# Decayed k turned by VectorE and 32x32 DMA moves, masked q split in another way, in a fused attention and mixer kernel

**Profiler page.** One profiled execution on the slowest core, in us unless ns is written; L12 is line 12 of the kernel. 1 busy time (PEld: TensorE's weight loads), 2 busy tenths in 40 slices (PEclk: granted clock), 3 DMA queues, 4 the chain that ended last, 5 costly groups with the idle time before them and its releaser, 6 DMA issues.

```text
span 723.5 us, 12712 instructions
## 1 busy us (share of the span) xinstructions
PE 718.9 (99%) x4230; PEld 676.7 (94%) x4230; DVE 473.0 (65%) x1245; ACT 325.4 (45%) x899; POOL 200.3 (28%) x354
## 2 busy tenths in 40 slices
PE   9999999999999999999999999999999999999998
PEld 7999999999999999999999999998888888888898
DVE  7988888875988875888884412347474655647361
ACT  6876544433544442544443331337353543527160
POOL 4876564333343332334432440210000000000000
PEclk9999999999999999999999999999999999999999
DMA  9965535542435544343531323012120111120201
GB/s 204 234 149 92 85 58 113 77 70 68 54 45 84 103 81 72 56 57 57 112 63 25 97 88 121 34 44 77 23 61 19 30 54 34 45 44 1 44 0 44
DMA packets 240751, 50.99 MB, mean 70 GB/s; under 512 B 221936, under 2 KB 237872, under 8 KB 240688
## 3 DMA queue, kind: packets, MB, share of 16 engines
q1 hardware_dynamic: 236368, 44.86, 32.9%
q0 software_dynamic: 1280, 4.72, 1.8%
q10 hardware_dynamic: 3040, 0.61, 0.5%
HBM read 37.17 MB, written 12.98 MB: 69 GB/s over the span
## 4 chain that ended last, share of the span: by engine, by line
PE 98%; DVE 1%; issue 0%; ACT 0%; POOL 0%; DVEq 0%; POOLq 0%
PE bank L889 21%; PE bank L905 21%; PE bank L971 14%; PE bank L993 11%; PE bank L801 5%; PE bank L980 4%; PE bank L769 4%; PE bank L877 4%; PE bank L842 3%; PE bank L1015 2%; PE bank L806 2%; PE bank L799 2%; PE bank L764 1%; PE bank L726 1%; PE bank L858 1%; PE bank L1002 1%
## 5 line engine op out<-in xcount | busy, mean ns | idle before, releaser
L1135 ACT ACTIVATE hid_hi<-bank 128x384 fp32r<-128x384 f32 x96 | 47.2, 492 | 117.5 <-PE bank L889 117.4
L1424 DVE SCALAR_TENSOR_TENSOR hid_lo<-bank,hid_hi 128x384 fp32r<-128x384 f32 x96 | 53.3, 555 | 68.2 <-ACT hid_hi L1135 67.3
L889 PE MATMUL bank<-u_hi,wch_hi 128*128 128x384 f32 x288 | 72.0, 357 | 0.0
L889 PE MATMUL bank<-u_lo,wch_hi 128*128 128x384 f32 x288 | 65.9, 336 | 0.0
L905 PE MATMUL bank<-hid_lo,wch_hi 128*128 128x384 f32 x288 | 65.6, 335 | 0.0
L889 PE MATMUL bank<-u_hi,wch_lo 128*128 128x384 f32 x288 | 65.6, 335 | 0.0
L905 PE MATMUL bank<-hid_hi,wch_hi 128*128 128x384 f32 x288 | 65.4, 334 | 0.0
L905 PE MATMUL bank<-hid_hi,wch_lo 128*128 128x384 f32 x288 | 65.4, 334 | 0.0
L633 POOL TENSOR_SCALAR_AFFINE_SELECT relu_k<-relu_k 128x256 f32<-128x256 f32 x72 | 29.3, 407 | 111.3 <-ACT relu_k L1117 111.3
L1100 ACT ACTIVATE x_hi<-bank 128x96 fp32r<-128x96 f32 x96 | 23.5, 245 | 78.3 <-PE bank L806 65.4
L1334 DVE SCALAR_TENSOR_TENSOR qs_lo<-qkd,rhead,qs_hi 96x128 fp32r<-96x128 f32 x144 | 50.8, 392 | 10.3 <-ACT qs_hi L1129 8.9
(11 more groups left out here) (202 smaller groups left out, 1741.2 us busy)
## 6 DMA issues: line engine op xcount, KB each, us to landing
w_raw<-in_moe_w_ch SPq DMA_DIRECT2D x12, 384.0 KB, 3.5
vt<-in_v SPq DMA_DIRECT2D x48, 72.0 KB, 2.3
x_scratch<-x_sum SPq DMA_DIRECT2D x18, 192.0 KB, 2.1
x_sum<-x_scratch SPq DMA_DIRECT2D x72, 48.0 KB, 2.2
out<-x_half SPq DMA_DIRECT2D x40, 64.0 KB, 1.9
qka_words<-in_alpha SPq DMA_DIRECT2D x49, 48.0 KB, 2.2
qka_words<-in_k SPq DMA_DIRECT2D x49, 48.0 KB, 2.3
qka_words<-in_q SPq DMA_DIRECT2D x49, 48.0 KB, 2.3
```

The lines of the kernel that those rows point to most:

```text
L889: mm = nc.tensor.matmul(dst, ch1_w(a, n % KC, jj), u[c][:, n % KC, half * HT:(half + 1) * HT], start=(n == 0), stop=(n == 3 * KC - 1))
L1135: nc.scalar.activation(dst, b_ring[t % 2][:, 0:HT], func).then_inc(tile_hi, 1)
L1424: ins = nc.vector.scalar_tensor_tensor(dst, src, 0.0, hi, ALU.max, ALU.subtract)
```

**Timings so far.**

| | before |
|---|---|
| time, median of 3 runs | 725.25 us (725.24 to 725.31) |
| span of the profiled execution | 723.5 us |
| TensorE matmul busy | 718.9 us, 99% |
| TensorE weight load busy | 676.7 us, 94% |
| VectorE busy | 473.0 us, 65% |
| ScalarE busy | 325.4 us, 45% |
| GpSimd busy | 200.3 us, 28% |
| chain that ended last | PE 98%, DVE 1% |
| granted TensorE clock | 1.000 |
| SyncE's DMA queue (q1) | 236368 packets, 44.86 MB, 32.9% of 16 engines |

**Reference program.**

```python
for t in range(S):
    state = alpha[:, :, t, :, None] * state + np.einsum('bhd,bhe->bhde', k[:, :, t], v[:, :, t])
    y[:, :, t] = np.einsum('bhd,bhde->bhe', q[:, :, t], state)
x = y.transpose(0, 2, 1, 3).reshape(B, S, H * D)          # 384 channels

xt = x.transpose(0, 2, 1)                                  # token and channel mixer
h = np.maximum(xt @ w_tok1, 0.0) @ w_tok2                  # 768 -> 256 -> 768
u = x + h.transpose(0, 2, 1)
x = u + np.maximum(u @ w_ch1, 0.0) @ w_ch2                 # 384 -> 1536 -> 384

x_prev = np.concatenate([np.zeros((B, 1, D)), x[:, :-1, :]], axis=1)
xk, xr = mu_k * x + (1 - mu_k) * x_prev, mu_r * x + (1 - mu_r) * x_prev
k = np.maximum(xk @ w_k, 0.0)                              # 384 -> 1024
out = 1 / (1 + np.exp(-(xr @ w_r))) * (k * k @ w_v)
```

**Patch.** In batches 1 to 3 the decayed k is no longer transposed by TensorE. VectorE's `transpose` turns each 32x32 block within its place into `kdb`, and SyncE moves the twelve blocks of a step (3 groups of 32 features, 4 of 32 tokens) to their places in `kdt` by one DMA each. ScalarE writes the two masked halves of q unrounded to `q_own` and rounds both with one further copy to `qs_hi`; VectorE makes `qs_lo` by one subtraction instead of two fused operations. SyncE's loads for the batches are ordered by slots, as the moves are. The ring of hidden tiles has two places (`HJ`) instead of three, and the low part of one mixed tile lies in `qs`.

```diff
--- before.py
+++ after.py
@@ -43,7 +43,7 @@
     KT = TOK // P
     NJ = CH // P
     NF = FF // P
-    HJ = 3
+    HJ = 2
     TM = HT // P
     UNITS = 2 * NJ
     TILES = KT + 2 * KC + UNITS
@@ -113,6 +113,8 @@
         rlast = sb("rlast", [P, 4])
         rhead = sb("rhead", [P, 4, 2])
         qkd = sb("qkd", [P, 6, P])
+        kdb = sb("kdb", [P, 2, P])
+        q_own = sb("q_own", [P, 2, 2 * P])
 
         qs = [sb(f"qs_{n}", [P, 2, 2 * P], F32R) for n in ("hi", "lo")]
         ks = [sb(f"ks_{n}", [P, 2, P], F32R) for n in ("hi", "lo")]
@@ -142,10 +144,10 @@
         relu_ring, mixed_ring = ([words[:, :, :].rearrange("p a c -> p (a c)")[:, 0:UT] for words in pair]
                                  for pair in ((relu_k, decays), (mixed, qkd)))
         x_flat = [x[n][:, :, :].rearrange("p a c -> p (a c)") for n in range(2)]
+        qs_flat = [qs[n][:, :, :].rearrange("p a c -> p (a c)") for n in range(2)]
         hid_flat = [hid[n][:, :, :].rearrange("p a c -> p (a c)") for n in range(2)]
         mix_out = [[[x_flat[n][:, c * UT:(c + 1) * UT] for c in range(KC)] for n in range(2)],
-                   [[x_flat[n][:, KC * UT:(KC + 1) * UT]] + [hid_flat[n][:, c * UT:(c + 1) * UT] for c in range(KC - 1)]
-                    for n in range(2)]]
+                   [[x_flat[n][:, KC * UT:(KC + 1) * UT], hid_flat[n][:, 0:UT], qs_flat[n]] for n in range(2)]]
         k2 = [wch2[n][:, 0:NF * UT].rearrange("p (j t) -> p j t", j=NF) for n in range(2)]
         x_rows = [x2_dram[b].rearrange("d s -> (d s)").rearrange("(k t c) -> k t c", k=2 * KC, c=P) for b in range(B)]
         xT = [x2_half[0][:, :, :], x_sum[:, 0:2 * KC:2, :]]
@@ -216,6 +218,7 @@
         qbd_ready = sem("qbd_ready")
         ks_hi_ready = sem("ks_hi_ready")
         split_ready = sem("split_ready")
+        qs_hi_ready = sem("qs_hi_ready")
         qkd_ready = sem("qkd_ready")
         scores_done = sem("scores_done")
         first_copied = sem("first_copied")
@@ -223,6 +226,8 @@
         am_copied = sem("am_copied")
         ks_lo_ready = sem("ks_lo_ready")
         kdt_ready = sem("kdt_ready")
+        kd_turned = sem("kd_turned")
+        kdt_moved = [sem(f"kdt_moved{n}") for n in range(2)]
         y_done = sem("y_done")
         xhi_ready = sem("xhi_ready")
         xlo_ready = sem("xlo_ready")
@@ -361,6 +366,14 @@
 
             return min(i, NST) if is_first(r) else (NC - 1) * (i // NC) + min(i % NC, NC - 1)
 
+        MOVES = 16 * (W2 // 32) * (P // 32)
+
+        def kdt_moves(r, i):
+
+            before = [j for j in range(i + 1) if j % 2 == i % 2 and step(1, j)[0] < NC - 1]
+            each = [j for j in range(STEPS) if j % 2 == i % 2 and step(1, j)[0] < NC - 1]
+            return MOVES * (len(each) * (r - 1) + len(before))
+
         def state_before(r, i):
 
             return i - NP + 1 if is_first(r) else NST * r + updates(r, i)
@@ -432,6 +445,17 @@
                 for h in range(2):
                     sp.dma_start(vt3[buf][:, 0:TM * W2].rearrange("p (c h d) -> p c h d", c=TM, h=2)[:, :, h, :],
                                  v[r, 2 * p + h, ts, :].rearrange("(c p) d -> p c d", p=P)).then_inc(v_loaded[buf], 16)
+
+            def move_kd(r, i):
+
+                if step(r, i)[0] == NC - 1:
+                    return
+                sp.wait_ge(kd_turned, NST * (r - 1) + updates(r, i) + 1)
+                sp.wait_ge(y_done, STEPS * r + i - 1)
+                for g in range(0, W2, 32):
+                    for t in range(0, P, 32):
+                        sp.dma_start(kdt[t:t + 32, i % 2, g:g + 32], kdb[g:g + 32, i % 2, t:t + 32])\
+                          .then_inc(kdt_moved[i % 2], 16)
 
             def store_x(b, k):
 
@@ -485,32 +509,41 @@
             for n, m in enumerate((mu_k, mu_r)):
                 sp.dma_start(mu[:, n, :], m.rearrange("(c p) -> p c", p=P),
                              allow_slow_non_contiguous=True).then_inc(mu_loaded, 16)
+            def batch_slot(r, s):
+                prep, yo = prepared(r, s), step_in(s, 2)
+                for k in range(2 * KC):
+                    if step_in(s - 1, 3) == unit_last(k):
+                        store_x(r, k)
+                    if step_in(s - 2, 3) == unit_last(k):
+                        load_x_blocks(r, k)
+                if s == 0 and r > 1:
+                    store_x(r - 1, 2 * KC - 1)
+                if s == 1 and r > 1:
+                    load_x_blocks(r - 1, 2 * KC - 1)
+                if r == 1 and s in (4, 6, 8):
+                    load_piece(NMIX - 5 + s // 2)
+                if prep is not None:
+                    nr, n = prep[0], prep[1] // TM + 1
+                    if prep[1] % TM == TM - 1 and n < HALVES - 1:
+                        load_half(nr, n + 1)
+                    if prep[1] % TM == TM - 1 and n >= HALVES - 1 and nr + 1 < B:
+                        load_half(nr + 1, n + 1 - HALVES)
+                    move_kd(*prep)
+                if yo is not None and yo % TM == TM - 1:
+                    n = yo // TM + 2
+                    if n < HALVES:
+                        load_half_v(r, n)
+                    elif r + 1 < B:
+                        load_half_v(r + 1, n - HALVES)
+
             load_half(1, 1)
             load_half_v(1, 1)
-            for n in range(2, 5):
-                if n == 2:
-                    load_piece(NMIX - 3)
-                load_half(1, n)
-                if n == 2:
-                    load_piece(NMIX - 2)
-                load_half_v(1, n)
-                if n == 2:
-                    load_piece(NMIX - 1)
+            move_kd(1, 0)
             for r in range(1, B):
-                if r > 1:
-                    for n in range(2, 5):
-                        load_half(r, n)
-                        load_half_v(r, n)
-                for unit in range(2 * KC):
-                    nr, n = divmod(HALVES * r + 5 + unit, HALVES)
-                    store_x(r, unit)
-                    if nr < B and n != 2:
-                        load_half(nr, n)
-                    if nr < B and n == 2:
-                        load_half_v(nr, 1)
-                    load_x_blocks(r, unit)
-                    if nr < B and n != 1 and n != 2:
-                        load_half_v(nr, n)
+                for s in range(SLOTS):
+                    batch_slot(r, s)
+            store_x(B - 1, 2 * KC - 1)
+            load_x_blocks(B - 1, 2 * KC - 1)
 
             for n in range(NMIX, NALL):
                 load_piece(n)
@@ -753,29 +786,21 @@
                     pe.wait_ge(am_ready, STEPS)
                 else:
                     pe.wait_ge(am_copied, STEPS * (r - 1) + i)
-                if i >= banks:
-                    pe.wait_ge(kdt_ready, NST * r + updates(r, i + 1 - banks))
+                if is_first(r) and i >= banks:
+                    pe.wait_ge(kdt_ready, updates(r, i + 1 - banks))
                 scores, kdT = scores_kdT(r, i)
                 if is_first(r) and c < NC - 1:
                     nc.tensor.transpose(kdT, qkd[0:W2, second_of(i), :], ident[0:W2, 0:W2])
-                pe.wait_ge(qbd_ready, 2 * (STEPS * r + i + 1))
                 if is_first(r):
-
+                    pe.wait_ge(qbd_ready, 2 * (i + 1))
                     mm = nc.tensor.matmul(scores, qkd[0:W2, second_of(i), :], qbd[0:W2, i % 2, :], start=True, stop=True)
                 else:
-                    pe.wait_ge(split_ready, 2 * (STEPS * (r - 1) + i + 1))
+                    pe.wait_ge(split_ready, STEPS * (r - 1) + i + 1)
                     pe.wait_ge(ks_lo_ready, STEPS * (r - 1) + i + 1)
                     for n, (a, b) in enumerate(PASSES):
                         mm = nc.tensor.matmul(scores, ks[a][0:W2, i % 2, :], qs[b][0:W2, i % 2, :],
                                               start=(n == 0), stop=(n == 2))
-                if is_first(r) or c == NC - 1:
-                    mm.then_inc(scores_done, 1)
-
-            def turn_k(r, i):
-
-                if step(r, i)[0] < NC - 1:
-                    nc.tensor.transpose(scores_kdT(r, i)[1], qkd[0:W2, second_of(i), :], ident[0:W2, 0:W2])\
-                        .then_inc(scores_done, 1)
+                mm.then_inc(scores_done, 1)
 
             def v_of(r, i):
 
@@ -802,7 +827,10 @@
                                           v_of(r, i)[:, h * D:(h + 1) * D],
                                           start=(h == 0 and c == 0), stop=(h == 1))
                 if c < NC - 1:
-                    pe.wait_ge(kdt_ready, NST * r + updates(r, i) + 1)
+                    if is_first(r):
+                        pe.wait_ge(kdt_ready, updates(r, i) + 1)
+                    else:
+                        pe.wait_ge(kdt_moved[i % 2], kdt_moves(r, i))
                     mm = nc.tensor.matmul(kv_ps, kdt[:, i % 2, 0:W2],
                                           v_of(r, i),
                                           start=True, stop=True)
@@ -825,8 +853,6 @@
                     attention_scores(r, sc)
```

(32 more changed lines are left out.)

**Forecast.** TensorE, busy 99% of the span, was taken to bound the kernel before; after, SyncE's queue needs 480 to 573 us in a 334 us stage, 146 to 240 us longer with no transpose saving: 925 us predicted, range 815 to 1000.

**Outcome.** New time over old: 1.495, so slower.

The kernel takes 1084.32 us (1083.29 to 1085.42, 4 runs) beside 725.25 us: 359 us more, ratio 1.495 (95% interval 1.4932 to 1.4969). It is slower, as forecast, but outside the forecast range of 815 to 1000 us.

A forecast was written before the change was run, and what follows sets the result against it.

The forecast's parts named there:

- Main cause: Attention stage, batches 1 to 3: 720 more DMAs make SyncE's queue need 480 to 573 us in 334; TensorE waits.
- Price of a move: SyncE's queue: each small DMA issue takes 0.37 to 0.50 us, nearly independent of size; 720 moves add 266 to 360 us.
- the 213 us of the other issues: SyncE's queue in the attention stage: present issues, 24 x 7.1 for q, k, alpha and v plus 18 x 2.4 for x blocks.
- a little: SyncE's queue: in-order waits and landing (about 2 us) add a little; somewhat cheaper small issues take some off.
- The lower end of that price: SyncE's queue: 0.37 us for a lone issue, used as the low price of each of 720 moves.
- The gain of 9 to 15 us from the removed transposes: TensorE, batches 1 to 3: 60 transposes removed at 0.14 to 0.25 us each; not given back once TensorE waits.
- No cost from the other parts of the change: VectorE and ScalarE stay near their present load with idle time; the hidden ring of 2 instead of 3 costs nothing.
- The other side, 713 us if the queue keeps up: SyncE's queue: small issues under 0.17 us let TensorE keep its saving, about 713 us; chance of faster 0.07.

**Why the prediction had the direction and missed the size.**

- **Main cause: foreseen.** The kernel is 359 us slower because 720 more DMAs, issued one after another on SyncE's one in-order queue, make that queue set the pace of the attention stage of batches 1 to 3. The prediction said so, and the direction was no luck. With TensorE's transposes back in place of the moves the kernel took 728.85 us instead of 1084.32; with half as many moves carrying the same bytes it took 865.23 us; with as many moves of a quarter of the bytes it stayed at 1085.41 us. In the chain of waits of the stage (what ended last, followed back) the moves' issues have 61.3%, and TensorE 0.5%.
- **Price of a move: too low, and this made the miss.** The step that failed was the price of an issue, "0.37 to 0.50 us", taken from transfers between DRAM and SBUF; the prediction called it unproven for small moves within SBUF, but looked for their price below it and not above. A move takes 0.59 us and 0.04 to the next, 0.63 us: 720 x 0.63 = 454 us, where 266 to 360 had been counted. With the 213 us of the other issues the queue needs 667 us; the forecast's upper end was 573. In the prediction's own sum this price gives 725 + 667 - 334 = 1058 us, past its range, beside 1084 measured. About 30 us of the stage's 697 are left, which the prediction named as "a little" and did not put into the sum: landings have 1.8% of the stage's chain (13 us), TensorE 0.5%, and some issues last longer than the usual, a move up to 1.7 us.
- **The lower end of that price was misread.** The 0.37 us are those of the store of x with an idle queue in front of it (0.366 to 0.377 us for all 18 of them). In the changed kernel the same store stands behind other issues and takes 0.53 us in the median. It was no price for a move in a run of twelve.
- **The gain of 9 to 15 us from the removed transposes: too high.** With the moves left out altogether the kernel took 724.57 us, 4.3 us below the run with transposes. The prediction counted 0.14 to 0.25 us for each, the length of its records for weights and matmul, but these overlap their neighbours. The chain of waits of the kernel before gives the transposes 1.6% of the 334 us stage, 5.3 us, and had the price nearly right.
- **No cost from the other parts of the change: not quite.** The new split of q, the shorter ring and the new order of the loads together made the kernel 3.4 us slower (ratio 1.0047), with k turned as before. This takes most of the 4.3 us that the transposes give back: even with no move at all the kernel is only 0.1% faster than before. The change as a whole had no more than that to win here.
- **The other side, 713 us if the queue keeps up: wrong as well.** With two moves in each step, which by the price above leaves the queue about 45 us of room in 334, the kernel took 740.75 us. Moves right behind a burst of twelve loads came late; TensorE waited 11.3 us for them.
- The Trainium skill, "DMA: Bandwidth & Descriptors", section "Anatomy of one DMA — SWDGE (gpsimd) path", says of transfers issued from GpSimd that completion dominates their fixed cost, not setup. For one move alone, issued from SyncE, the trace agrees in the order (1.7 us from issue to landing, of which 0.59 us on the queue). For twelve in a row, step after step, the landings overlap and the issue is the price: landings of moves are 0.5% of the stage's chain.

**What to carry to other kernels.**

Before work moves from a busy engine to DMAs, count the issues on the queue that gets them, times the time from one start to the next in a full stretch of that queue, and hold the sum against the stage: here bytes and the DMA engines' share told nothing of it. Do not take the price from an issue with an idle queue in front of it. Price a DMA of a new kind (here SBUF to SBUF) as uncertain upwards too. Look at what stands in the queue ahead of moves that an engine waits for: a burst of loads there made them late, even with room on average. Whether another order, or a second engine's queue, would have carried the moves was not tried. What TensorE gained here from dropping a short instruction was near its share of the chain of waits, and not the length of its record.

**What the runs showed of the hardware.**

- In a run of its like, an issue holds SyncE's queue for 0.47 us from DRAM to SBUF and 0.59 us from SBUF to SBUF, whether the second moves 1 KB (591 ns), 4 KB (590 ns) or 8 KB in twice the rows (597 ns).
- What stands in front of an issue counts: the store of x took 0.37 us with an idle queue in front, 0.47 right behind a load and 0.58 right behind a move; a load took 0.58 us right behind a move, and a move 0.51 right behind a load. Why the issue behind a move is held longer was not tried.
- VectorE's transpose of 96x128 words within 32x32 blocks takes 0.30 us (60 of them, 304 ns in the mean). The Trainium skill, "VectorE: DVE Perf Modes", section "The three transpose paths", says that VectorE transposes within 32x32 blocks only. The changed kernel is built on that, and shows the price of putting the blocks in place by DMA, 12 x 0.63 = 7.6 us of queue in each step.
- A starved TensorE shows less idle time than it lost: of the stage's 363 us it shows 258 as waits for the moves and 8.5 as waits for the low part of q, while its busy time rose by 96 us at a lower granted clock (mean 0.79 of 2.4 GHz in the stage, 1.00 before; 0.50, that is 1.2 GHz, in the 2.8 us behind a wait of 4.85 us). With TensorE at 0.5% of the stage's chain, the low clock is, by that chain, a consequence and no further cause.
